# Summing four groups of partial logits on TensorE instead of VectorE, in an attention and two mixture-of-experts kernel

## What was changed

The transposes of `lraw` against the identity become matmuls with `slotsum` as the moving operand, so each subtile comes out as 108 tokens x 128 with the four groups summed and the sums repeated in each group. The DVE reduce into `lsum` and the broadcast read of it are gone: the four `tensor_scalar` read the PSUM bank. `lsum` and its semaphore are dropped.

```diff
@@ def logits(i), VectorE
-                dve.tensor_reduce(lsum[0:SUB, :, :], bank[7][0:SUB, :].rearrange("p (n g s) -> p n s g", g=4, s=SLOTS), X, ALU.add).then_inc(s_ls, 1)
-                dve.wait_ge(s_ls, i + 1)
                 for s in range(NS):
-                    dve.tensor_scalar(lcur[0:SUB, s, :].rearrange("p (g s) -> p g s", s=SLOTS), bc(lsum[0:SUB, s:s + 1, :], [SUB, 4, SLOTS]),
-                                      gx[0:SUB, s:s + 1], pad[0:SUB, cols(i, s)], ALU.mult, ALU.add).then_inc(s_lc, 1)
+                    dve.tensor_scalar(lcur[0:SUB, s, :], bank[7][0:SUB, s * P:(s + 1) * P], gx[0:SUB, s:s + 1], pad[0:SUB, cols(i, s)],
+                                      ALU.mult, ALU.add).then_inc(s_lc, 1)
@@ def logits(i), TensorE
                 for s in range(NS):
-                    mm = pe.transpose(bank[7][0:SUB, s * P:(s + 1) * P], lraw[:, s * SUB:(s + 1) * SUB], ident)
+                    mm = pe.matmul(bank[7][0:SUB, s * P:(s + 1) * P], lraw[:, s * SUB:(s + 1) * SUB], slotsum, start=True, stop=True)
                 mm.then_inc(s_c2, 1)
```

More of the change, by code:

```diff
@@ L199, in program @@
         pT = put("pT", [NS, SLOTS], at=b)
-        lsum = put("logits_of_rows", [NS, SLOTS], at=b)
         b_end = b[0]
@@ L397, in program @@
         s_ht, s_hra, s_hrv = sem("s_h_turned"), sem("s_h_rows_act"), sem("s_h_rows_dve")
-        s_c1, s_lraw, s_c2, s_lc = sem("s_logit_parts"), sem("s_lraw"), sem("s_logit_parts_turned"), sem("s_lcur")
-        s_ls = sem("s_logits_of_rows")
+        s_c1, s_lraw, s_c2, s_lc = sem("s_logit_parts"), sem("s_lraw"), sem("s_logits"), sem("s_lcur")
         s_c3 = sem("s_logits_turned")
```

## The computation

```python
def reference(**kwargs):
    attn_out = _attn_ref(q, k, v)                   # linear attention with decay, fp32
    x = attn_out as (3072, 512)
    x = _moe_ref(x, w_gate, w_output_gate, w1, w2)  # one of 8 experts for each token
    return _moe2_ref(x, phi, w1, w2)                # soft mixture: 32 slots

def _moe_ref(x, w_gate, w_output_gate, w1, w2):
    ...
        h = np.maximum(x[mask] @ w1[e], 0.0)
        ye = h @ w2[e]
        out[mask] = gate_w[mask, None] * eom[mask, e, None] * ye

def _moe2_ref(x, phi, w1, w2):
    logits = x @ phi                                # (3072, 32)
    d = softmax of logits over the tokens
    slot_input = d.T @ x
    ...                                             # 8 experts with 4 slots each
    c = softmax of logits over the slots
    return c @ slot_out
```

## Baseline

| | before |
|---|---|
| median of 3 runs | 454.17 us (453.74 to 460.83) |
| profiled execution, its own time | 454.17 us |
| its span | 452.2 us |
| mean granted clock | 0.981 |
| PE busy | 427.6 us (95%) |
| DVE busy | 223.2 us (49%) |
| ACT busy | 154.7 us (34%) |
| GpSimd busy | 150.8 us (33%) |
| PE's share of the chain that ended last | 86% |
| DVE's share of the chain that ended last | 2% |

### Its profile

How to read it: one execution, slowest core, us unless ns; L and a number is a source line. 1 busy time by engine, 2 the same in 40 slices (tenths; PEclk the granted TensorE clock), 3 DMA queues, 4 the chain that set the end, 5 groups by cost and what they waited for, 6 DMA issues and landing times.

```text
span 452.2 us, 10942 instructions
## 1 busy us (share of the span) xinstructions
PE 427.6 (95%) x4498; PEld 333.8 (74%) x4498; DVE 223.2 (49%) x448; ACT 154.7 (34%) x309; POOL 150.8 (33%) x144
## 2 busy tenths in 40 slices
PE   4969999999999999999999999999999999999980
PEld 4858888886576877977797798788779776644550
DVE  4656867677841444463554454454544623542141
ACT  2112221215332443444444443444444432211141
POOL 2442523220430437337335343363270170320000
PEclk9999999999699999999999999999999999999986
DMA  8999999998589579296495494692841976999998
GB/s 276 411 421 418 425 416 423 423 388 290 197 281 335 180 245 346 75 335 239 118 358 203 138 384 133 186 384 74 267 144 46 337 274 209 383 411 425 418 350 268
DMA packets 33394, 131.50 MB, mean 291 GB/s; under 512 B 5621, under 2 KB 12430, under 8 KB 26446
## 3 DMA queue, kind: packets, MB, share of 16 engines
q1 hardware_dynamic: 24558, 116.48, 68.3%
q0 software_dynamic: 5200, 7.95, 6.4%
q10 hardware_dynamic: 3600, 6.56, 3.8%
HBM read 117.66 MB, written 13.30 MB: 290 GB/s over the span
## 4 chain that ended last, share of the span: by engine, by line
PE 86%; DMA 7%; DVE 2%; SPq 1%; issue 1%; ACT 1%; DVEq 0%; ACTq 0%
PE bank L1446 12%; PE bank L1448 11%; PE bank L1447 11%; PE gbank L1329 5%; PE ybank L1379 4%; DMA qkv<-in_qkv 4%; PE bank L1352 4%; PE ybank L1557 3%; PE ybank L1538 3%; PE gbank L1513 3%; PE ybank L1513 3%; PE bank L1708 3%; PE ybank L1397 3%; PE ybank L1493 3%; DMA out<-orow 2%; PE ybank L1372 2%
## 5 line engine op out<-in xcount | busy, mean ns | idle before, releaser
L1446 PE MATMUL bank<-xT_hi,w_hi 128*128 128x432 f32 x256 | 97.5, 381 | 0.0
L1448 PE MATMUL bank<-xT_hi,w_lo 128*128 128x432 f32 x256 | 92.0, 360 | 0.0
L1447 PE MATMUL bank<-xT_lo,w_hi 128*128 128x432 f32 x256 | 91.9, 359 | 0.0
L656 POOL DMA_INDIRECT slot_logits<-lcur,logit_row_of_row x32 | 46.0, 1438 | 86.8 <-DVE lcur L1113 79.4
L763 ACT ACTIVATE hT<-bank 128x432 f32<-128x432 f32 x64 | 33.9, 529 | 104.6 <-PE bank L1448 90.5
L924 DVE TENSOR_TENSOR w_lo<-w_raw,w_hi 128x1024 fp32r<-128x1024 f32 x30 | 36.6, 1221 | 48.7 <-ACT w_hi L723 44.1
L1446 PEld LDWEIGHTS bank<-xT_hi,w_hi 128*128 128x128 f32 x256 | 48.1, 188 | 12.4 <-issue 10.1
L643 POOL DMA_INDIRECT xg<-x_rows,token_of_row x32 | 33.7, 1055 | 66.9 <-PE ybank L1463 38.8
L1447 PEld LDWEIGHTS bank<-xT_lo,w_hi 128*128 128x128 f32 x256 | 48.5, 190 | 1.8
L1448 PEld LDWEIGHTS bank<-xT_hi,w_lo 128*128 128x128 f32 x256 | 48.1, 188 | 2.3
L649 POOL DMA_INDIRECT gate_of_row<-gate_scales,token_of_row x32 | 33.0, 1030 | 29.1 <-DMA gate_scales<-gT 19.6
(11 more groups left out here) (216 smaller groups left out, 638.5 us busy)
## 6 DMA issues: line engine op xcount, KB each, us to landing
qkv<-in_qkv SPq DMA_DIRECT2D x21, 1024.0 KB, 13.8
w_raw<-in_w SPq DMA_DIRECT2D x32, 512.0 KB, 4.9
w<-in_w SPq DMA_DIRECT2D x8, 2048.0 KB
units<-in_v SPq DMA_DIRECT2D x12, 1024.0 KB, 14.2
units<-in_w2t SPq DMA_DIRECT2D x20, 512.0 KB, 10.4
units<-in_v SPq DMA_DIRECT2D x5, 2048.0 KB
x_rows<-xrow ACTq DMA_DIRECT2D x25, 256.0 KB, 7.2
units<-in_w2t SPq DMA_DIRECT2D x3, 2048.0 KB, 16.5
```

What stands on the lines that cost most here:

```text
L656: pool.indirect_dma_start(lt_d, bass.IndirectOffsetOnAxis(ap=at, axis=0), lcur[0:SUB, s, 0:SLOTS], None).then_inc(s_ltst, 16)
L1446: pe.matmul(out, wh, xh, start=first_, stop=False)
L1447: pe.matmul(out, wh, xl, start=False, stop=False)
L1448: return pe.matmul(out, wl, xh, start=False, stop=last_)
```

## On the chip

Change in run time: +0.72%.

| | before | after |
|---|---|---|
| median of 20 runs | 454.73 us | 458.02 us |
| ratio after to before | | 1.0072 (95% interval 1.0049 to 1.0094) |
| span of the profiled execution | 452.2 us | 456.2 us |
| mean granted clock | 0.981 | 0.986 |
| PE busy | 427.6 us | 431.0 us |

The account below looks back on a forecast made before the run. The prediction took TensorE to bound the kernel where the change acts. It summed 3.2 us in the loop and 0.1 us in the last chunk, with the final stage unchanged, to +3.3 us: 457.4 us, range 455.6 to 459.0.

Parts of the forecast that it names:

- the longer hold of TensorE: Main loop: four fp32 matmuls replacing four transposes add 0.46 us a chunk on PE, 3.2 us over seven chunks.
- The reduce of 0.69 us: Main loop: removing this DVE reduce from each chunk is off the path and worth about nothing there.
- The last chunk: Last chunk: lcur about 0.3 us earlier, but transposes of hT start 0.45 us later; net +0.1 to +0.2 us.
- The rival: Final stage: loads saturate the DMA queues and absorb PE's longer slot; about 453.8 us; no separate chance given.

Follow-up runs that it names:

- VectorE's part alone: Changed kernel with its four matmuls turned back into transposes, no reduce, groups left unsummed; ratio to the kernel before 0.9997 (0.9968 to 1.0025).
- TensorE's part alone: Kernel before with its four transposes of lraw as fp32 matmuls against the identity, reduce kept; ratio 1.0066 (1.0043 to 1.0090), 3.0 us.

## Review

### Why the prediction was right, and where one term was off

Before, TensorE turned the four partial sums of the logits with four transposes in each chunk and VectorE added them; after, four fp32 matmuls with a 0/1 matrix do both at once. The kernel became slower by 0.72%, 454.73 to 458.02 us.

- **The main cause is the longer hold of TensorE.** In the kernel before, the matmul group takes 0.44 us of an unbroken chain on that engine, with four records of 0.11 us; an fp32 matmul of the same shape is two records, so the group takes 0.88 us. The period of a chunk rose from 31.65 to 32.08 us, at a granted clock of 1.00 in both, and in seven chunks that is 3.0 to 3.1 us. With only the transposes turned into fp32 matmuls, against an identity and with VectorE's reduce kept, the period was again 32.08 us and the time rose by 0.66% (0.43% to 0.90%). With the matmuls issued twice the period rose to 32.97 us. The prediction had 0.46 us a chunk and 3.2 us in all, from the spacing of the fp32 matmuls after the loop; this step held.

- **The reduce of 0.69 us was worth nothing in the loop.** The prediction said so because TensorE reads VectorE's result only a whole h tile later. That held: the result was finished 0.49 us before TensorE came to it. With the reduce taken out and the transposes kept, the four groups left unsummed, the period stayed 31.65 us and the ratio was 0.9997 (0.9968 to 1.0025). The busy time of VectorE that was saved, 3.5 us, only became idle time.

- **The last chunk was mis-sized, and the sign was wrong.** The prediction put +0.1 to +0.2 us there: `lcur` would come about 0.3 us earlier without the reduce, but TensorE would come to its transposes 0.45 us later. `lcur` came no earlier. Its last write ended 2.54 us behind the start of the group, where it had been 2.53 us: the matmuls took 0.47 us more and the four writes 0.26 us more (404 instead of 342 ns each, now reading PSUM), which the prediction left out, and this is what the reduce gave. The last transpose of `lcur` follows the last write in both kernels, so they end at the same distance too, 2.90 us. Behind them the stretch to the weighted sum was shorter, so that from this group to the slot sums it took 12.38 us where it had taken 12.64 us, -0.26 us. Taken apart, without the reduce it took 12.03 us, with the fp32 matmuls but the reduce kept 13.10 us (402.56 - 389.46). So the reduce is worth 0.6 to 0.7 us there and the matmuls cost 0.35 to 0.46 us, and the two nearly cancel. Of 3.3 us this is a detail; the terms of loop and last chunk add up to +2.8 us, inside the measured 2.2 to 4.3 us. That the forecast of +3.3 us met the measured 3.3 us to a tenth is partly luck.

- **The rival, that a saturated DMA in the final stage takes up TensorE's longer slot, did not come true.** From the slot sums to the end of the first products for the output, the chain took the same time in both kernels, 427.32 - 397.58 = 29.74 us and 430.73 - 400.99 = 29.74 us, and so it did with the matmuls issued twice (436.46 - 406.72). Had the loads held TensorE there, a later start would have shortened this stretch. The rest, in which the chain waits for transfers of output rows, took 24.9 us before and 25.5 us after, and 24.5 to 27.1 us over six profiled kernels. That is nearly as much spread as the whole change, so a part of a microsecond given back there can't be excluded.

The rule that the sum rests on, a transpose as one record and an fp32 matmul as two, is in this case's trace as 4498 and 4530 records of TensorE. The Trainium skill, page "TensorE: Matmul & The Clock Gate", section "Terms", calls the transpose mode four times faster for FP32. No run here shows four: at 128 moving columns and 108 weight columns a call took 0.11 us as a transpose and 0.22 us as a matmul, a factor of two, and the measurement decides.

### What to carry to other kernels

Work moved from an engine with idle time to the one whose chain never breaks costs its full price in each round, however small; look at the chain inside the loop before counting what the other engine saves. Merging a sum into a transpose isn't free for fp32: here the transpose was the cheap form and the matmul twice its price, and a quarter of the output columns took only a fifth off it. The merge gained only where TensorE waits for VectorE's sum, here once in eight chunks, and there 0.4 us of the gain of 0.6 us was taken back.

### What the runs showed of the hardware that was not expected

- GpSimd's scatters of `lcur` took 46.0 us in all before and 34.3 us after, with nothing changed in them. Timeline of both kernels in the loop, GpSimd's first scatter beside VectorE's pass over the weights (L924, now L922), before:

```profile
328.14 2.49 POOL L656 DMA_INDIRECT slot_logits<-lcur,logit_row_of_row  x1 [7.60 <-DVE lcur L1113]
...
328.53 1.21 DVE L924 TENSOR_TENSOR w_lo<-w_raw,w_hi 128x1024 fp32r<-128x1024 f32 x1
...
330.93 1.00 POOL L656 DMA_INDIRECT slot_logits<-lcur,logit_row_of_row  x1 [0.30 <-issue]
```

and after:

```profile
330.71 1.01 POOL L654 DMA_INDIRECT slot_logits<-lcur,logit_row_of_row  x1 [7.38 <-DVE lcur L1109]
...
331.30 1.22 DVE L922 TENSOR_TENSOR w_lo<-w_raw,w_hi 128x1024 fp32r<-128x1024 f32 x1
...
332.03 1.35 POOL L654 DMA_INDIRECT slot_logits<-lcur,logit_row_of_row  x1 [0.30 <-issue]
```

  Before, that pass starts 0.39 us into the first scatter, which takes 2.49 us; after, it starts 0.59 us into it, and it takes 1.01 us. The second scatter starts inside the pass after and takes 1.35 us, where it took 1.00 us before. The fourth took 1.54 us before, beside the next such pass, and 0.98 us after, without one. All four kernels without VectorE's reduce have 34.3 us, and both with it 46.0 us, so it goes with VectorE's part of the change. Why 0.2 us of shift decides between 1.0 and 2.5 us was not tried. The Trainium skill, page "SBUF — State Buffer", section "SBUF: two separate sides", says that VectorE and GpSimd share one pair of ports as an exclusive lock, which a VectorE instruction with two SBUF inputs takes only against a GpSimd operation that reads SBUF, and that whichever starts first keeps it for its whole length. The pass has two such inputs. The second scatter after, which started behind it, would fit; the first scatter before doesn't, since it had started ahead of the pass and was held up all the same. GpSimd is not on the path in the loop: with VectorE's part alone its 11.7 us were saved as well, and the time was that of before.

- In the last chunk VectorE's product `pT` starts about 0.7 to 1.0 us after the modelled end of the transposes that it waits for, and this in five of six kernels, always within about 0.1 us of the end of GpSimd's third scatter (before: 391.15 us against 390.20 + 0.99 = 391.19 us). In the sixth, with TensorE's part alone, it starts 0.2 us after the transposes and inside that scatter. This is where the last chunk's 0.26 us lie; what releases it stays open.
